# Switching the second part of each expert's tile on TensorE by its row count, with the general part moved behind the last known tile and a buffer of its own for expert 0's second rows

### Which function is being tuned?

```python
def _moe2_ref(x, w_skip, w_gate, w1, w2):      # x 2304x512, 8 experts
    do_compute = x @ w_skip > 0
    xc = x[do_compute]
    logits = xc @ w_gate
    e_idx = np.argmax(logits, axis=1)
    ...                                         # gate_w: softmax value of the chosen expert
    for e in range(E):
        mask = e_idx == e
        h = np.maximum(xc[mask] @ w1[e], 0.0)
        y[mask] = gate_w[mask, None] * (h @ w2[e])
    out = x.copy()
    out[do_compute] = xc + y
```

### Which lines change?

A flag for each of the eight experts, whether it has more than 128 rows, is made on VectorE early. For tiles 1 to 7 TensorE loads the flag and has two short switches: one around the second part's up products, one around its down products; the other side of each is one small matmul that signals in its place. Transposes of the second part are always done. For tile 1 the second part's up products go ahead of the second half of the main up products, and its down products are divided: half ahead of the main down products, half behind their first half. TensorE's program for tiles 1 to 7 is now straight, with the question for more than eight tiles behind tile 7 and the loop behind that. Tile 0's second rows have a buffer of their own, and the gather of tile 2's second rows is issued ahead of the store of tile 0's. On GpSimd the last two stores of slots go ahead of the gathers for tile 1, and tile 0's main store goes behind two of the loads of slots. VectorE computes tile 0's second output rows two chunks earlier.

```diff
+        xg_first = sb("xg_first", [P, QD], to=moe)
...
-            gather_rest(0, late_slots[:, 0:1])
+            gather_rest(0, late_slots[:, 0:1], xg_first)
+            scatter_slots(NT - 1)
             pool.wait_ge(late_slots_done, 2)
             gather_main(1, late_slots[:, 1:2])
-            gather_rest(1, late_slots[:, 2:3])
-            scatter_slots(NT - 1)
+            gather_rest(1, late_slots[:, 2:3], xg_rest[1])
             pool.wait_ge(first_main_done, 1)
-            scatter_main(0, 0, 0)
             pool.wait_ge(gathered[0], 16)
-            pool.wait_ge(gathered_rest[0], 16)
             pool.wait_ge(slots_stored, 16 * NT * TJ)
             load_slots(gather_slots[0], 2 * N, gather_slots_in[0])
             load_slots(scatter_slots_of[0], 0, scatter_slots_in[0])
+            scatter_main(0, 0, 0)
             load_slots(scatter_slots_of[1], N, scatter_slots_in[1])
...
                     rest_at(gather_at[0], gather_slots[0], gather_at_done)
+                    pool.wait_ge(gather_at_done, 1)
+                    gather_rest(0, gather_at[0][:, :], xg_rest[0])
                     scatter_rest(0, 0, 0)
-                    pool.wait_ge(gather_at_done, 1)
-                    gather_rest(0, gather_at[0][:, :])
...
+            nc.vector.tensor_scalar(over_f[:, :], counts[:, 0:E], float(P), None, ALU.is_gt).then_inc(meta_chain, 1)
+            dve.wait_ge(meta_chain, 2)
+            nc.vector.tensor_copy(over_i[:, :], over_f[:, :]).then_inc(over_done, 1)
...
+                if is_second(t):
+                    rest_rows(0, 0, 0)
                 next_lo(6, 7)
                 if is_second(t):
-                    rest_rows(0, 0, 0)
                     rest_rows(t, s, p)
...
+            def rest_up_if(over, t, p):
+                with pe.If(over > 0):
                     rest_up(t, p)
+                with pe.Else():
+                    rest_out_free(t)
+                    pe.wait_ge(xe_rest_done, t + 1)
+                    idle(rest_out[:, QD:]).then_inc(rest_up_done, 1)
+
+            def rest_down_if(over, t, p, fs=range(EFB)):
+                with pe.If(over > 0):
+                    rest_down(t, p, fs)
+                with pe.Else():
+                    pe.wait_ge(hT_rest_done, t + 1)
+                    idle(rest_out).then_inc(rest_down_done, 1)
...
             def routed_tile(s, p, t, more=True):
-                if is_first(t):
-                    return
-                if isinstance(t, int):
-                    over_tile(t, p)
+                over = over_of(t)
...
+                else:
+                    rest_up_if(over, t, p)
+                    e_up(t, p, 0)
+                    transpose_h_rest(t)
+                    e_up(t, p, 1, range(KD // 2))
+                    rest_down_if(over, t, p)
+                    e_up(t, p, 1, range(KD // 2, KD))
+                    transpose_h(t, 0)
...
-            expert_tiles(pe, tiles_known, routed_tile)
+            pe.wait_ge(over_done, 1)
+            for t in range(1, E):
+                routed_tile(t // 2, t % 2, t, more=t < E - 1)
+            pe.wait_ge(meta_done, 1)
+            total = pe.value_load(meta[0:1, 3 * T1:3 * T1 + 1], min_val=1, max_val=MAXT)
+            with pe.If(total > E):
...
```

More of the change, by code:

```diff
@@ L65 @@
 SLOTS_IN = 32
-FILL = 32
+FILL = 16
 ROWS = E * N
@@ L229, in program @@
         second_slot = sb("second_slot", [P, TJ])
+        over_f = sb("over_f", [1, E])
+        over_i = sb("over_i", [1, E], I32)
         ov_counts = sb("ov_counts", [1, E])
@@ L406, in program @@
         first_slots_in = sem("first_slots_in")
+        over_done = sem("over_done")
         second_slot_done = sem("second_slot_done")
@@ L785, in _ @@
                 link(nc.gpsimd.memset(xg_rest[i][:, :], 0.0))
+            link(nc.gpsimd.memset(xg_first[:, :], 0.0))
             for t in range(BT, NT):
@@ L808, in gather_main, with gather_rest @@
                                         bounds_check=last_token, oob_is_err=False).then_inc(gathered[p], 16)
-            def gather_rest(p, at):
-                pool.indirect_dma_start(xg_rest[p][:, :], None, x2_quarters, bass.IndirectOffsetOnAxis(at, 0),
+            def gather_rest(p, at, dst):
+                pool.indirect_dma_start(dst[:, :], None, x2_quarters, bass.IndirectOffsetOnAxis(at, 0),
                                         bounds_check=last_quarter, oob_is_err=False).then_inc(gathered_rest[p], 16)
@@ L824, in gather @@
                     take_gather_waits(2 * t - (E + 2))
-                gather_rest(p, gather_at[p][:, :])
+                gather_rest(p, gather_at[p][:, :], xg_rest[p])
             def scatter_rest(t, p, uses):
@@ L1388, in _ @@
             dve.wait_ge(meta_chain, 1)
+            nc.vector.tensor_scalar(over_f[:, :], counts[:, 0:E], float(P), None, ALU.is_gt).then_inc(meta_chain, 1)
+            dve.wait_ge(meta_chain, 2)
+            nc.vector.tensor_copy(over_i[:, :], over_f[:, :]).then_inc(over_done, 1)
             for ch in range(SECOND_CH, ECH - 3):
                 second_lo(ch)
-            meta_links = [1]
+            meta_links = [2]
             def find_more_tiles(part):
@@ L1457, in rest_rows @@
                                                    scatter_slots_of[p][:, :, :].bitcast(F32)[:, 1, 1:2],
-                                                   xg_rest[p][:, :], ALU.mult, ALU.add).then_inc(rest_rows_done, 1)
+                                                   xg_first[:, :] if is_first(t) else xg_rest[p][:, :], ALU.mult, ALU.add).then_inc(rest_rows_done, 1)
                 if is_first(t):
@@ L1634, in transpose_main, with transpose_rest @@
                 last.then_inc(xe_transposed, 1)
-            def transpose_rest(p):
-                nc.tensor.transpose(pxT_rest, xg_rest[p][:, :], ident[:, :]).then_inc(xe_rest_transposed, 1)
+            def transpose_rest(rest_of):
+                nc.tensor.transpose(pxT_rest, rest_of[:, :], ident[:, :]).then_inc(xe_rest_transposed, 1)
             def next_main(t, p, uses):
@@ L1646, in next_rest @@
                 wait(pe, hT_rest_done, t)
-                transpose_rest(p)
+                transpose_rest(xg_rest[p])
             def up_weights_split(t):
@@ L1726, in transpose_h_rest, with rest_down @@
                 last.then_inc(rest_transposed, 1)
[L1728 to L1731, removed]
+            def rest_down(t, p, fs=range(EFB)):
+                if fs[0] == 0:
+                    down_weights_split(t, EFB - 1)
+                    pe.wait_ge(hT_rest_done, t + 1)
+                for f in fs:
                     terms = rest_weights(t, p, EUPCH + f)
@@ L1738, in rest_down @@
                                                     stop=(f == EFB - 1 and n == len(terms) - 1))
-                last.then_inc(rest_down_done, 1)
+                if fs[-1] == EFB - 1:
+                    last.then_inc(rest_down_done, 1)
             def idle(bank):
@@ L1745, in over_of @@
             def over_of(t):
[L1746 to L1750, removed]
+                flag = over_i[0:1, t:t + 1] if isinstance(t, int) and t < E else meta[0:1, bass.ds(t + (2 * T1 - E), 1)]
+                return pe.value_load(flag, min_val=0, max_val=1)
+            def rest_up_if(over, t, p):
+                with pe.If(over > 0):
                     rest_up(t, p)
[L1752 to L1773, removed]
+                with pe.Else():
[6 more added lines that the diff above has]
+                with pe.Else():
+                    pe.wait_ge(hT_rest_done, t + 1)
+                    idle(rest_out).then_inc(rest_down_done, 1)
             def list_late(e):
@@ L1812, in _ @@
             transpose_h(0, 0)
-            e_up(0, 0, 1, range(2, KD - 1))
+            e_up(0, 0, 1, range(2, KD))
             gate_ranks(NT - 1, px2[1])
-            e_up(0, 0, 1, range(KD - 1, KD))
             e_down(0, 0, 0, 0, range(2))
@@ L1822, in _ @@
             pe.wait_ge(gathered_rest[0], 16)
-            transpose_rest(0)
+            transpose_rest(xg_first)
             e_down(0, 0, 0, 1, range(FPO - 2, FPO - 1))
@@ L1831, in _, with next_tile @@
             e_up(1, 1, 0)
+            def next_tile(t, p, uses):
+                next_main(t, p, uses)
+                next_rest(t, p, uses)
             def routed_tile(s, p, t, more=True):
-                if is_first(t):
-                    return
-                if isinstance(t, int):
-                    over_tile(t, p)
-                else:
[L1839 to L1843, removed]
@@ L1844, in routed_tile @@
-                e_down(t, p, s + p, 0, range(FPO // 2))
-                transpose_h(t, 1)
-                e_down(t, p, s + p, 0, range(FPO // 2, FPO))
+                over = over_of(t)
+                if is_second(t):
+                    rest_up_if(over, t, p)
[3 more added lines that the diff above has]
+                    transpose_h(t, 0)
+                    with pe.If(over > 0):
+                        rest_down(t, p, range(EFB // 2))
```

(30 more changed lines are left out.)

### Where does the old version spend its time?

The page is one execution under the profiler, slowest core; times in us unless marked ns, Lnnn a source line. Parts: engine busy times, 40 slices in busy tenths (PEclk is TensorE's granted clock), DMA queues, the critical chain, the costliest instruction groups (busy, mean ns, idle before and its releaser), DMA issues.

```text
span 686.6 us, 14404 instructions
## 1 busy us (share of the span) xinstructions
PE 658.4 (96%) x5159; PEld 545.4 (79%) x5164; DVE 362.9 (53%) x1327; ACT 349.0 (51%) x1010; POOL 164.3 (24%) x210
## 2 busy tenths in 40 slices
PE   8989999999999999999999999999998979999975
PEld 4578888888888889989889899898886657777754
DVE  2867874555455534334344243343776257787741
ACT  4878866665655533333333333334554255776730
POOL 3346521231223102001001010010031545445521
PEclk9999999999999999999999999999999989999988
DMA  6557734323421261200201102002232817888830
GB/s 211 176 160 246 259 118 158 99 70 120 155 76 41 80 226 68 93 1 4 90 1 36 56 0 92 0 0 93 93 109 95 249 50 202 295 276 274 262 105 15
DMA packets 45285, 81.59 MB, mean 119 GB/s; under 512 B 6721, under 2 KB 10817, under 8 KB 45217
## 3 DMA queue, kind: packets, MB, share of 16 engines
q1 hardware_dynamic: 41232, 75.01, 33.5%
q0 software_dynamic: 3440, 4.67, 2.6%
q10 hardware_dynamic: 544, 1.05, 0.4%
HBM read 64.54 MB, written 16.94 MB: 119 GB/s over the span
## 4 chain that ended last, share of the span: by engine, by line
PE 82%; DVE 7%; issue 3%; ACT 3%; POOL 2%; DMA 2%; POOLq 0%; DVEq 0%
PE ph L1556 27%; PE px L1569 26%; PE pe_h L1669 6%; PE py L1689 5%; PE pscore L1506 3%; PE rest_out L1717 3%; PE ptrans L1515 3%; PE rest_out L1736 2%; PE pctx L1528 2%; DVE w_lo L1133 2%; PE px L1789 1%; POOL probs L758 1%; PE ph L1580 1%; DMA more_raw<-we 1%; PE phT L1678 1%
## 5 line engine op out<-in xcount | busy, mean ns | idle before, releaser
L1556 PE MATMUL ph<-x_hi,w_hi 128*128 128x256 f32 x576 | 166.0, 288 | 0.4 <-DVE x_lo L1194 0.4
L1556 PE MATMUL ph<-x_lo,w_hi 128*128 128x256 f32 x576 | 160.4, 278 | 0.0
L1556 PE MATMUL ph<-x_hi,w_lo 128*128 128x256 f32 x576 | 160.2, 278 | 0.0
L1291 DVE SCALAR_TENSOR_TENSOR gated<-gated,ph 128x256 f32<-128x256 f32 x144 | 60.5, 420 | 181.5 <-ACT gated L1007 181.5
L1569 PE MATMUL px<-w_hi,g_hi 128*128 128x512 f32 x288 | 117.7, 409 | 0.6 <-DVE g_lo L1300 0.5
L1556 PEld LDWEIGHTS ph<-x_hi,w_hi 128*128 128x128 f32 x576 | 108.2, 188 | 7.6 <-issue 3.3
L1569 PE MATMUL px<-w_hi,g_lo 128*128 128x512 f32 x288 | 113.6, 394 | 0.0
L1569 PE MATMUL px<-w_lo,g_hi 128*128 128x512 f32 x288 | 113.0, 392 | 0.0
L1556 PEld LDWEIGHTS ph<-x_lo,w_hi 128*128 128x128 f32 x576 | 108.7, 189 | 3.7
L1556 PEld LDWEIGHTS ph<-x_hi,w_lo 128*128 128x128 f32 x576 | 108.6, 189 | 0.0
L1007 ACT ACTIVATE gated<-ph 128x256 f32<-128x256 f32 x144 | 54.9, 381 | 95.2 <-PE ph L1556 95.1
(11 more groups left out here) (232 smaller groups left out, 999.2 us busy)
## 6 DMA issues: line engine op xcount, KB each, us to landing
more_raw<-we SPq DMA_DIRECT2D x84, 256.0 KB, 5.9
w_raw<-wf SPq DMA_DIRECT2D x32, 256.0 KB, 4.5
w_raw<-we SPq DMA_DIRECT2D x28, 256.0 KB, 4.5
vs<-vw SPq DMA_DIRECT2D x16, 384.0 KB, 3.2
qs<-qT SPq DMA_DIRECT2D x16, 288.0 KB, 3.9
ks<-kT SPq DMA_DIRECT2D x16, 288.0 KB, 4.4
xT_dram<-x_stage SPq DMA_DIRECT2D x16, 288.0 KB, 3.0
x_lo<-xT_dram SPq DMA_DIRECT2D x8, 512.0 KB, 4.2
```

Source lines behind the costliest of these rows:

```text
L1291: nc.vector.scalar_tensor_tensor(gated[s % 2][:, :], gated[s % 2][:, :], 1.0, ph[s % 2][:, 0:TT], ALU.add, ALU.mult).then_inc(gated_done, 1)
L1556: last = nc.tensor.matmul(ph[f % 2][:, 0:TT], up_w(w, k, f), x[p][:, k, :], start=(at == 0 and n == 0), stop=(at == KD - 1 and n == 2))
```

### How long did it take before?

| | |
|---|---|
| median of three executions | 687.95 us |
| the profiled execution's own time | 688.22 us |
| its span in the profile | 686.6 us |
| TensorE busy over the span | 658.4 us, 96% |
| VectorE busy, ScalarE busy | 362.9 us (53%), 349.0 us (51%) |
| GpSimd busy | 164.3 us, 24% |
| mean DMA rate over the span | 119 GB/s |
| mean granted TensorE clock | 0.987 of full speed |

### Did it help?

Change in run time: -1.2%.

The kernel with the change took 679.27 us (median of four executions, 677.95 to 680.68) beside 688.2 us for the kernel before. The ratio is 0.9883, with a 95% interval from 0.9861 to 0.9906: faster by 8.9 us in the medians and by about 8 us by the ratio. The profiled executions are 688.22 us before (span 686.6 us) and 678.25 us after (span 676.6 us), so the traces have to account for 10.0 us.

The account below looks back on a forecast made before the run. TensorE was taken to set the pace in the expert stage. 688 - 9 (idle times) - 5 (skipped second parts) + 7 (flag loads and switches) = 681 us, between 671 and 699 us.

Parts of the forecast that it names:

- the first term: Expert stage: removing TensorE's two long idle times, at tiles 2 and 7, saves some 9 us, net of 1.5 us for tile 1's gathers.
- The gaps of TensorE at tile 2 and tile 7: Tile 2's gather behind a store, 4.6 us; tile 7's long jump, 4.3 us, about 6 us with slow products.
- The order of the slot stores: GpSimd queue: tile 1's gathers, now issued behind two stores of slots, cost about 1.5 us of the gather's saving.
- The skips: One or two of seven tiles have at most 128 rows and skip second-part products of 1.86 and 1.88 us: about 5 us.
- The price of the switches: TensorE's seven flag loads and fourteen switches add 7 us, half a microsecond per switch; at 2 us each, 28 us.

### Why the prediction came out right, and which of its terms were wrong

The change made the kernel faster because three of the seven switched tiles have at most 128 rows and skip the second part. With every other part of the change in place and every flag set, the kernel took 692.28 us instead of 679.27 us, and was slower than the kernel before (ratio 1.0068). The two gaps that the change removes brought 4 to 7 us each, but a delayed gather and a lost overlap took as much back. The forecast was 681 us, from 688 - 9 - 5 + 7: two gaps removed, one or two tiles that skip, the price of the switches. The measured 679.27 us is close to it by luck: the first term held in part, the other two did not, a fourth was missing, and the errors cancel.

- **The gaps of TensorE at tile 2 and tile 7 were read rightly.** With the own buffer for expert 0's second rows and the early gather alone, the kernel took 681.15 us beside 687.02 us, 5.9 us less (6.9 us by the ratio of 0.9899); the forecast had 4.6 us, and did not count the stretch at half clock behind such a gap. With the general part behind tile 7 alone it took 681.53 us beside 686.52 us, 5.0 us less (4.3 us by the ratio of 0.9937), and in the trace the tiles on both sides of the gap shortened by 6.1 us, the 6 us that were forecast. The list of waits had put this gap down to a weight split; it was the branch.
- **The order of the slot stores was mis-sized: 1.5 us forecast, about 6 us measured.** With the two stores issued behind tile 1's gathers again the changed kernel took 671.59 us against 679.27 us, 6 us less by the ratios and at like clocks. The forecast gave no working for its 1.5 us; in the kernel before, the two stores take GpSimd 1.03 and 0.99 us. Issued ahead of the gather they took 1.58 and 2.50 us and put it 4.1 us later, from 530.95 to 535.05 us. There it stood behind the stores and beside the weight loads that start at 534.59 us, and landed after 6.0 us instead of 3.5 us; which of the two slowed it is not shown. TensorE idled 6.6 us and ran on slowly: the stretch from 541 to 547 us has a mean granted clock of 0.69 in the changed kernel. With the stores put back a stretch at half clock came from 549 to 552 us instead, so the total shows little more than the idle time.
- **The skips were under-counted: 5 us forecast, about 13 us measured.** The forecast took the mean number of rows, 138, and guessed one or two tiles of seven. There were three, and one was tile 1, whose second part multiplies both halves of the weights and is twice as long (3.59 and 3.70 us before the change).
- **The price of the switches was wrong: 7 us forecast, nothing to be seen.** The product behind a switch follows the one ahead of it without a gap, taken or not. There are fifteen of them and not fourteen, since tile 1 has three. This holds for switches that stay within a tile; on TensorE the one branch past tile 7 and the loop cost 4.35 us of idle time, while VectorE passed its own in 0.3 us, from 657.53 to 657.83 us. The Trainium skill, "Runtime: NRT & Kernel Launch", section "Instruction fetch mechanics", says that a taken branch whose target lies outside the pages of instructions at hand must wait until they are fetched. The 4.35 us agree with that in kind. How far any of these jumps goes was not measured, so that distance is what tells them apart is argued, not shown.
- **A term was missing: the second down products no longer cover the split of the hidden rows.** The forecast counted the switches around these products and had no term for their place. They moved, from behind the transposes of the main hidden rows to ahead of them, and ScalarE's 0.59 us and VectorE's 0.69 us of splitting, with the hand-overs between them, stand open as idle time of TensorE: 1.51 us in each tile from 2 to 7 and 1.94 us in tile 1, 11.0 us in all. In tiles 2, 3, 4 and 6, some 6 us, the new order does that; in tiles 1, 5 and 7 the skip does, since nothing is left to run there. With the products back behind the transposes, tiles 2, 3 and 4 shortened from 19.0 to 17.65 us, and tile 6 by only 0.2 us, with ScalarE waiting there for weight loads. The kernel took 676.49 us, 0.2% better by ratio, with overlapping intervals; executions with like granted clocks differ by 2.1 to 3.5 us.

The spans of the traces add up, if the way from the kernel before to the changed one is taken over the kernel with every flag set, whose span is 690.6 us. Ahead of tile 0 the way to it brings 0.5 us, tile 2's early gather 6.1 us (from tile 0 to tile 2 27.26 us instead of 33.40 us) and the branch 6.1 us. But from tile 0 to tile 2 the kernel with every flag set takes 37.14 us, 9.9 us more than those 27.26 us: 6.7 us of waiting for tile 1's gather, and for the rest mostly, by estimate, half clock behind it. And its tiles 2 to 7 are 0.3 to 1.7 us longer each, 6.9 us together, than in the kernel before (tiles 6 and 7 as they were with the branch gone). So it ends 4.0 us above the 686.6 us before. The skips then bring 14.0 us, some 2 us of them by the clock, to 676.6 us: a gain of 10.0 us in all.

Three parts of the change were not tried alone: tile 0's later main store, VectorE's earlier second rows, and the new order within tile 1.

### What carries over to other kernels?

When a diff wraps an operation in a condition, look first at whether it has also moved, and read from the chain of waits what ran in parallel with it: work of 1.88 us that looks like pure cost can be the cover of a 1.5 us hand-over to two other engines. A gap that the list of waits puts on work that the next instruction does not need deserves a look at the program around it: here it was a branch past a whole tile and a loop, and placing the rare case behind the common one removed it. Price a reordering on a queue that issues gathers by where the gather then lands among other transfers, not by the issue time of what was put ahead of it. And when two traces of nearly one kernel are compared, look at the granted clock first: 3.5 us between two of them here were clock, as much as the change under test was worth.

### What was not expected of the hardware?

- Moving the feed-forward's buffers by 64 bytes slowed its 1,728 up products of 128x256 by 3 to 5 ns each, from 288, 278 and 278 ns to 291, 283 and 282 ns, and the expert stage began at 523.31 us instead of 516.49 us. The same kernel took 688.75 us with the shift and 681.15 us without. Which of the buffers matters was not tried.
- Fifteen data-dependent switches and seven flag loads on TensorE left no idle time in the trace, while one branch past a tile and a loop left 4.35 us. The Trainium skill, "Advanced Engine Details and Errata", section "Control Flow Timing", gives about 108 ns for a compare and branch. The trace shows no gap of that size in front of a product behind a switch; that the switch runs while earlier products are still at work is the likely reason, and no run here shows it.
- An indirect gather of 128 rows landed 3.5 us after its issue with slots stored behind it, and 6.0 us after with two slot stores ahead of it and weight loads starting 0.46 us before its issue.
- The same 1.94 us of idle time of TensorE in tile 1 was followed by a stretch at a granted clock of 0.50 in two kernels (the change with the slot stores put back, from 549 to 552 us, and the change with the second down products put back, from 560 to 562 us) and stayed at 1.00 in the changed kernel. In the two slow ones, the part of tile 1 from the small product in place of its second up products to that in place of its last second down products took 11.27 us, in the changed kernel 9.69 us. None of the waits of 1.5 us from tile 2 on had such a stretch behind it in the changed kernel.
